# The last stage of an attention, mixture-of-experts and gated-convolution kernel: its order of work, its last stores and its filler matmuls

## The chip, the cores and the metric

The kernel runs on one core of one Trainium2 chip. A core has five engines, each with its own instruction queue that runs strictly in the order of the program: TensorE (PE, matmuls into PSUM), VectorE (DVE), ScalarE (ACT), GpSimd (POOL) and SyncE (SP, which here only issues DMA transfers). They meet through semaphores. The metric is the device time of one execution in microseconds (us). The kernel before takes 567.82 us, the median of 3 runs (566.81 to 569.35).

## The reference, cut to what matters

Three stages follow one another: windowed attention, a mixture of experts in which each token goes to one of 8 experts, and a gated convolution. The change lies in the last one and in the handover to it.

```python
def _moe2_ref(x, w_val, conv_w, w_out):          # x: 4 x 576 x 512, the experts' output
    xp = np.concatenate([np.zeros((B, K - 1, D)), x], axis=1)     # K = 5 taps, zero pads in front
    gate_pre = np.zeros((B, S, D))
    for k in range(K):
        gate_pre += conv_w[k][None, None, :] * xp[:, k:k + S, :]
    gate = 1.0 / (1.0 + np.exp(-gate_pre))
    val = x @ w_val
    return gate * val @ w_out
```

## The kernel before, in words

**Precision.** Every large matmul is done in three passes (`passes`, L1234): each operand is held as a rounded high part and a low part, the remainder, and high by high, high by low and low by high are added in PSUM. So each matrix that a matmul reads needs a cast (high) and a subtraction (low).

**The expert stage** walks over up to 25 tiles of 128 sorted tokens (ST = 25; 23 of them are in use with these inputs). DVE copies each finished tile out of PSUM into `y_sb` (`copy_y`, L990), and the tile is then stored to the DRAM tensor `y_sorted` by ACT's queue (`store_y`, L1141). SP waits for each landing in turn (L515) and counts it in `y_count`. The two tiles that are not in use are still copied and stored.

**The convolution stage** works on 4 batches of 576 tokens, transposed, so that the 512 channels lie on partitions in 4 chunks of 128. One step n of 16 is one chunk of one batch. In a step:

- POOL fetches rows of `y_sorted` by index into `y_rows` (`gather_y`, L729, 24 row tiles of 96 tokens in all).
- PE transposes row tiles (`transpose_rows`, L1463). ACT copies each out of PSUM to `cT` (L1176) and casts it to `cT_high` (L1177, both in `high_c`); DVE subtracts to get `cT_low` (`low_c`, L1028). The row tiles of the next batch are spread over the 4 steps of a batch by `c_tiles`: 2, 2, 1 and 1.
- PE multiplies by `w_val` (`value`, 24 matmuls of 288 columns).
- ACT does the first of 5 taps into `gate_acc` (`tap0`, L1185); DVE adds the four others (`tap`, L1040, one after the other, each waits for the one before); ACT takes the sigmoid into `gate` (L1192).
- DVE multiplies `gate` with the value in PSUM into `gated` (`apply_gate`, L1049); ACT casts that to `gT_high` (`high_gated`, L1197); POOL subtracts to get `gT_low` (`low_gated`, L738).
- PE multiplies finished batches by `w_out` (`project`, 12 matmuls of 512 columns, 18 of them in all, tau = 0 to 17), ACT copies the result out (`copy_out`, L1203), SP stores it. `c_outs` puts tau 0 to 8 into steps 5 to 13, tau 9 to 12 into step 15 and the rest behind it.

The order around this is written out by hand. `value(n)` waits for `apply_gate(n - 2)` (`gated_done`), since it writes into the same PSUM banks. The transposes of row tile i wait for `low_c(i - 2)` (`cT_split`) for the same reason. `project(tau)` waits until the low parts of all the batches that it reads are there (`g_split`). In steps 0 to 3 PE also issues 8 matmuls each whose result nobody reads (`keep_clock`, L1241, the filler matmuls).

At the start of the stage ACT waits for `pads_ready`: POOL zeroes the pads of `cT` (a memset, L754) after it has issued 8 row fetches. `cT` lies where weights lay before.

## Time and profile before

| what | us |
|---|---|
| median of 3 runs | 567.82 |
| the profiled execution | 568.9 |
| its span in the trace | 566.8 |
| convolution stage in it, from the first transposes to the end | 436.5 to 566.8 |
| of it, from the first value to the last project | 445.1 to 563.7 |

Busy time in the whole span: PE 544.1 us (96%), DVE 258.9 (46%), ACT 216.4 (38%), POOL 297.7 (53%). These are means over stages with different limits; what bounds the convolution stage is read from that stretch alone. Times of rows count from the start of the span. The difference of 2.1 us between the profiled execution and its span lies outside what the trace shows.

### The profile page before, as it was taken

The page shows a single profiled execution, that of the slowest core. Times are in us where ns is not written, and L with a number is a line of the kernel's source. Part 1 is how long each engine was busy: PE and PEld are TensorE (multiplying, and loading weights), DVE is VectorE, ACT ScalarE, POOL GpSimd, SP SyncE. Part 2 cuts the span into 40 slices and gives each one's busy share as a digit, 9 for nine tenths or more (in the row PEclk, how much of TensorE's full clock was granted, in tenths as well). Part 3 has the DMA queues.
Part 4 walks back from the last instruction along what each step waited for, and adds up shares of the span by engine and source line. Part 5 has one row for each costly group of instructions (what it writes and reads, how often), then busy time and mean ns, then how long its engine had stood idle before and what let it go on. Part 6 is the DMA issues. An engine that isn't in the chain of part 4 may idle for free.

```text
span 566.8 us, 10093 instructions
## 1 busy us (share of the span) xinstructions
PE 544.1 (96%) x3285; PEld 463.6 (82%) x3285; DVE 258.9 (46%) x849; ACT 216.4 (38%) x505; POOL 297.7 (53%) x212
## 2 busy tenths in 40 slices
PE   7999999988699999999999999999997899999997
PEld 4899999975588888888888888888886798999986
DVE  2777777768322122122112123112115599989700
ACT  3877777751121122122112112112114455654332
POOL 7227666001684789350789865988705335622210
PEclk9999999997899999999999999999998699999999
DMA  9778698138699969882676996797514411311012
GB/s 258 241 213 309 160 375 243 49 74 297 205 317 334 337 230 373 319 247 73 230 256 238 337 304 216 245 395 261 171 39 136 136 29 56 102 48 39 38 74 93
DMA packets 55316, 114.79 MB, mean 203 GB/s; under 512 B 9504, under 2 KB 17696, under 8 KB 54880
## 3 DMA queue, kind: packets, MB, share of 16 engines
q1 hardware_dynamic: 34624, 55.66, 29.5%
q0 software_dynamic: 13584, 45.37, 24.5%
q10 hardware_dynamic: 7056, 13.05, 6.9%
q8 instruction: 34, 0.56, 0.4%
q14 instruction: 18, 0.15, 0.1%
HBM read 90.65 MB, written 23.41 MB: 201 GB/s over the span
## 4 chain that ended last, share of the span: by engine, by line
PE 94%; DVE 2%; ACT 1%; issue 1%; DMA 1%; ACTq 0%; DVEq 0%; PEldq 0%; POOLq 0%
PE bank L1234 63%; PE bank L1255 8%; PE bank L1277 5%; PE bank L1400 4%; PE bank L1241 3%; PE bank L1264 3%; PE bank L1300 2%; PE bank L1371 2%; PE bank L1463 2%; PE bank L1289 1%; DMA x_in<-x_tokens,token_idx 1%; PE bank L1443 0%; ACT hidden L1136 0%; ACT h_high L1147 0%; DVE h_low L1000 0%
## 5 line engine op out<-in xcount | busy, mean ns | idle before, releaser
L617 POOL TENSOR_TENSOR w_low<-stage,w_high 128x2048 fp32r<-128x2048 f32 x28 | 129.0, 4610 | 20.1 <-DMA stage<-in_moe_w 9.2
L1083 ACT ACTIVATE probs<-shifted,negmax 96x128 f32<-96x128 f32 x192 | 66.5, 395 | 29.8 <-PE bank L1264 19.1
L1234 PE MATMUL bank<-w_high,x_high 128*128 x184 | 74.3, 404 | 1.7 <-DVE x_low L984 1.7
L1234 PE MATMUL bank<-w_high,h_high 128*128 x184 | 73.7, 401 | 0.0
L1234 PE MATMUL bank<-w_low,x_high 128*128 x184 | 72.4, 394 | 0.0
L1234 PE MATMUL bank<-w_high,x_low 128*128 x184 | 72.4, 393 | 0.0
L984 DVE TENSOR_TENSOR x_low<-bank,x_high 128x512 fp32r<-128x512 f32 x25 | 17.3, 691 | 120.0 <-ACT x_high L1130 120.0
L1234 PE MATMUL bank<-w_high,h_low 128*128 x184 | 71.9, 391 | 0.0
L1234 PE MATMUL bank<-w_low,h_high 128*128 x184 | 71.8, 390 | 0.0
L1130 ACT CAST x_high<-bank 128x512 fp32r<-128x512 f32 x25 | 14.7, 588 | 138.9 <-PE bank L1371 138.9
L1147 ACT CAST h_high<-bank 128x512 fp32r<-128x512 f32 x50 | 26.9, 590 | 103.3 <-PE bank L1400 97.5
L1040 DVE SCALAR_TENSOR_TENSOR gate_acc<-cT,convw,gate_acc 128x576 f32<-128x576 f32 x64 | 64.7, 1029 | 2.2 <-ACT gate_acc L1185 1.7
L990 DVE TENSOR_SCALAR y_sb<-bank,prob_slot 128x512 f32<-128x512 f32 x25 | 18.8, 750 | 97.4 <-PE bank L1234 97.4
L809 DVE CUSTOM_DVE_ANT_0 shifted<-bank,masks 96x128 f32<-96x128 f32 x192 | 44.2, 283 | 27.8 <-PE bank L1255 27.8
L1255 PE MATMUL bank<-kT,qT 128*96 128x256 f32 x192 | 54.1, 407 | 2.1 <-issue 2.1
L738 POOL TENSOR_TENSOR gT_low<-gated,gT_high 128x576 fp32r<-128x576 f32 x16 | 22.9, 1431 | 56.2 <-ACT gT_high L1197 56.2
L1234 PEld LDWEIGHTS bank<-w_high,x_high 128*128 128x128 f32 x184 | 34.9, 190 | 8.7 <-issue 2.0
L1234 PEld LDWEIGHTS bank<-w_high,x_low 128*128 128x128 f32 x184 | 35.0, 190 | 7.4
L1234 PEld LDWEIGHTS bank<-w_high,h_low 128*128 128x128 f32 x184 | 34.5, 188 | 7.4
L1234 PEld LDWEIGHTS bank<-w_low,x_high 128*128 128x128 f32 x184 | 35.0, 190 | 6.5
L595 POOL DMA_DIRECT2D w_high<-in_moe_w x21 | 15.9, 762 | 46.3 <-PE bank L1234 45.4
L1234 PEld LDWEIGHTS bank<-w_low,h_high 128*128 128x128 f32 x184 | 34.6, 188 | 6.6
(194 smaller groups left out, 1118.9 us busy)
## 6 DMA issues: line engine op xcount, KB each, us to landing
stage<-in_moe_w SPq DMA_DIRECT2D x32, 1024.0 KB, 7.5
w_high<-in_moe_w POOLq DMA_DIRECT2D x21, 1024.0 KB, 9.3
y_sorted<-y_sb ACTq DMA_DIRECT2D x25, 256.0 KB, 4.4
x_sorted<-gathered SPq DMA_DIRECT2D x21, 256.0 KB, 5.3
x_in<-x_sorted ACTq DMA_DIRECT2D x21, 256.0 KB, 4.3
vwin<-in_v POOLq DMA_DIRECT2D x3, 1560.0 KB, 9.7
out<-o_sb SPq DMA_DIRECT2D x18, 256.0 KB, 2.0
kT<-in_k POOLq DMA_DIRECT2D x24, 152.0 KB, 4.1
```

The source lines that it names most:

```text
L617: g.tensor_tensor(low, stage[:, c % 2, :], high.bitcast(F32), ALU.subtract).then_inc(split_done, 1)
L738: g.tensor_tensor(gT_low[:, c, at], gated[:, n % 2, :], gT_high[:, c, at].bitcast(F32), ALU.subtract).then_inc(g_split, 1)
L809: d.tensor_tensor_reduce(out=shifted[:, j % 2, u, :], in0=bank[0:QB, j % 2, u * KB:(u + 1) * KB], in1=masks[:, which, :], scale=-SCALE, sc ...
L984: d.tensor_tensor(x_low[:], bank[:, 0, :], x_high[:].bitcast(F32), ALU.subtract).then_inc(xin_split, 1)
L990: d.tensor_scalar(y_sb[:, tile % YB, :], bank[:, 5, :], prob_slot[:, tile:tile + 1], None, ALU.mult).then_inc(y_copied, 1)
L1040: d.scalar_tensor_tensor(acc, cT[:, bb % 2, c, which:which + SEQ], convw[:, c, which:which + 1], acc, ALU.mult, ALU.add).then_inc(taps_don ...
L1083: a.activation(probs[:, j % 2, u, :], shifted[:, j % 2, u, :], ACT.Exp, bias=negmax[:, j % 2, u:u + 1], scale=-1.0).then_inc(exp_done, 1)
L1147: a.copy(h_high[:, g * 512:(g + 1) * 512], bank[:, 3 + g, :]).then_inc(hid_high, 1)
L1234: ins = mm(dst, l, r, start=first and i == 0, stop=last and i == 2)
L1255: ins = mm(bank[0:QB, j % 2, w * 2 * KB:(w + 1) * 2 * KB], qT[:, b % 2, n, t * QB:(t + 1) * QB], kT[:, n, :, t * QB:t * QB + KB], start=Tr ...
L1277: ins = mm(bank[0:QB, 4 + j % 2, u * OUTC:(u + 1) * OUTC], probsT[:, j % 2, u * QB:(u + 1) * QB], vwin[:, b % 2, n, PW * i + u // 2, u % 2 ...
L1400: ins = tr(bank[:, 3 + kk // 4, (kk % 4) * 128:(kk % 4 + 1) * 128], hidden[:, kk * 128:(kk + 1) * 128], ident[:])
```

## The change

It touches four engines, and it adds no work and takes away only the 32 filler matmuls.

- PE: no filler matmuls. `value(n)` comes ahead of the transposes in every step (before, only in step 0).
- `c_tiles`: 2, 2, 2 and 0 row tiles in the 4 steps of a batch.
- DVE: `low_c` of the row tiles of step n - 1 stands right behind `apply_gate(n - 1)`; before, `low_c` of step n stood between the taps of step n.
- POOL: `low_gated` comes one step later, and waits in addition for the first DVE tap of the step it is in. The pads are zeroed before the row fetches, as soon as the tiles of the expert before the last are done.
- ACT: `tap0(n + 1)` and `high_gated(n - 1)` stand ahead of `high_c`, and so ahead of the sigmoid; the first `high_c` waits for the last expert tile, not for the pads, for which only `tap0(0)` waits.
- The stores of y tiles 23 and 24 go from ACT's queue to SP's, in the loop in which SP waits for each tile's landing.

```diff
         def c_tiles(n):
             bb, c = n // KD, n % KD
-            at = NQ * (bb + 1) + (0, 2, 4, 5)[c]
-            return range(at, at + (2, 2, 1, 1)[c]) if bb + 1 < BATCH else range(0)
+            at = NQ * (bb + 1) + 2 * c
+            return range(at, at + 2) if bb + 1 < BATCH and c < KD - 1 else range(0)
...
@@ SP @@
             for tile in range(ST):
+                if tile >= ST - 2:
+                    store_y(sp, tile)
                 sp.wait_ge(y_stored[tile % YB], 16 * (tile // YB + 1))
                 sp.sem_inc(y_count, 1)
...
@@ POOL: low_gated(n), then its program @@
                po.wait_ge(g_high_done, n + 1)
+                if n + 2 < C_STEPS:
+                    po.wait_ge(taps_done, (TAPS - 1) * (n + 2) + 1)
...
+            free_at = po.value_load(expert_end[0:1, EXPERTS - 2:EXPERTS - 1], min_val=1, max_val=ST)
+            po.wait_ge(tiles_done, free_at + 1)
+            settle(po)
+            g.memset(cT[:, :, :, 0:PAD], 0.0).then_inc(pads_ready, 1)
             batch_stored(0)
...
             po.wait_ge(tiles_done, ST + 1)
-            g.memset(cT[:, :, :, 0:PAD], 0.0).then_inc(pads_ready, 1)
             po.wait_ge(y_count, ST)
             free, t = NQ, YR
-            for n in range(C_STEPS + 1):
-                if n >= 1:
-                    low_gated(n - 1)
+            for n in range(C_STEPS + 2):
+                if n >= 2:
+                    low_gated(n - 2)
...
@@ DVE @@
                    tap(n, 1)
                 if n >= 1:
                     apply_gate(n - 1)
+                    for i in c_tiles(n - 1):
+                        low_c(i)
                 if n < C_STEPS:
-                    tap(n, 2)
-                    for i in c_tiles(n)[:1]:
-                        low_c(i)
-                    tap(n, 3)
-                    for i in c_tiles(n)[1:]:
-                        low_c(i)
-                    tap(n, 4)
+                    for which in range(2, TAPS):
+                        tap(n, which)
...
@@ ACT @@
-                tile_step(s // 2, s % 2, x_load=s + 2 < ST, x_next=s + 1 < ST)
-            store_y(ST - 1)
+                tile_step(s // 2, s % 2, x_load=s + 2 < ST, x_next=s + 1 < ST, y_before=s < ST)
...
-            act.wait_ge(pads_ready, 1)
+            act.wait_ge(tiles_done, ST + 1)
             for i in range(NQ):
                 high_c(i)
+            act.wait_ge(pads_ready, 1)
             tap0(0)
             for n in range(C_STEPS):
+                if n + 1 < C_STEPS:
+                    tap0(n + 1)
+                if n >= 1:
+                    high_gated(n - 1)
                 for i in c_tiles(n):
                     high_c(i)
-                if n + 1 < C_STEPS:
-                    tap0(n + 1)
                 sigmoid(n)
-                if n >= 1:
-                    high_gated(n - 1)
...
@@ PE @@
             for n in range(C_STEPS):
-                if n == 0:
-                    value(n)
+                value(n)
                 for i in c_tiles(n):
                     transpose_rows(i)
-                if n > 0:
-                    value(n)
-                if n < KD:
-                    keep_clock(wo_high, 8, 6)
                 for tau in c_outs[n]:
                     project(tau)
```

How the instructions stand on DVE from the end of the opening of the convolution stage (the last `low_c` and plain copy of the first batch) into its first steps. Before (L1040 is a tap, L1049 `apply_gate`, L1028 `low_c`, L1020 the plain copy):

```order
L1028 TENSOR_TENSOR cT_low<-bank,cT_high 128x4x96 x2
L1020 COPY cT<-bank 128x4x96
L1040 SCALAR_TENSOR_TENSOR gate_acc<-cT,convw,gate_acc 128x576 x2
L1028 TENSOR_TENSOR cT_low<-bank,cT_high 128x4x96
L1040 SCALAR_TENSOR_TENSOR gate_acc<-cT,convw,gate_acc 128x576
L1028 TENSOR_TENSOR cT_low<-bank,cT_high 128x4x96
L1040 SCALAR_TENSOR_TENSOR gate_acc<-cT,convw,gate_acc 128x576 x2
L1049 TENSOR_TENSOR gated<-bank,gate 128x576
```

Now, in the same place (the lines are shifted: L1053 is a tap, L1062 `apply_gate`, L1041 `low_c`, L1033 the plain copy):

```order
L1041 TENSOR_TENSOR cT_low<-bank,cT_high 128x4x96 x2
L1033 COPY cT<-bank 128x4x96
L1053 SCALAR_TENSOR_TENSOR gate_acc<-cT,convw,gate_acc 128x576 x5
L1062 TENSOR_TENSOR gated<-bank,gate 128x576
L1041 TENSOR_TENSOR cT_low<-bank,cT_high 128x4x96 x2
L1053 SCALAR_TENSOR_TENSOR gate_acc<-cT,convw,gate_acc 128x576 x4
```

The five taps at the head are the four of step 0 and the first of step 1; no `low_c` stands among the taps of step 0 any more, and in a later step the two `low_c` follow `apply_gate` ahead of the last three taps.

ACT, in step 4 and at the beginning of step 5, before (L1176 and L1177 are `high_c`, L1185 `tap0`, L1192 the sigmoid, L1197 `high_gated`, L1203 `copy_out`):

```order
L1176 COPY cT<-bank 128x4x96
L1177 CAST cT_high<-bank 128x4x96
L1176 COPY cT<-bank 128x4x96
L1177 CAST cT_high<-bank 128x4x96
L1185 ACTIVATE gate_acc<-cT,convw 128x576
L1192 ACTIVATE gate<-gate_acc 128x576
L1197 CAST gT_high<-gated 128x576
L1203 COPY o_sb<-bank 128x512
```

Now, in steps 4 and 5 (L1189 `tap0`, L1201 `high_gated`, L1180 and L1181 `high_c`, L1196 the sigmoid, L1207 `copy_out`):

```order
L1189 ACTIVATE gate_acc<-cT,convw 128x576
L1201 CAST gT_high<-gated 128x576
L1180 COPY cT<-bank 128x4x96
L1181 CAST cT_high<-bank 128x4x96
L1180 COPY cT<-bank 128x4x96
L1181 CAST cT_high<-bank 128x4x96
L1196 ACTIVATE gate<-gate_acc 128x576
L1207 COPY o_sb<-bank 128x512
```

`tap0` and the cast of the gated value have moved ahead of the four copies of the row tiles; the sigmoid now stands behind all of these.

## Rows read from the trace of the kernel before

**Rows 1.** Chain that ended last, from 440: start us, us, what.

```profile
445.11 5.39 PE bank L1234 x24
450.50 0.66 PE bank L1463 x8
...
454.13 3.21 PE bank L1234 x24
457.34 1.84 PE bank L1241 x8
...
475.48 6.00 PE bank L1234 x36
```

**Rows 2.** Busy us by stretch: length, PE, PEld, DVE, ACT, POOL, PEclk, DMA, GB/s.

```profile
434.00:436.00 2.00, 0.00 (x0) 0.00 (x0) 2.00 (x4) 1.93 (x3) 1.58 (x2) 1.00 0.65 148
436.00:440.00 4.00, 1.51 (x8) 1.25 (x8) 2.56 (x5) 2.06 (x6) 2.21 (x4) 0.53 0.90 246
...
445.00:450.00 5.00, 5.00 (x23) 5.00 (x23) 3.22 (x5) 1.28 (x3) 3.78 (x5) 0.51 0.59 165
...
481.30:563.70 82.40, 82.40 (x477) 72.55 (x475) 51.95 (x60) 36.24 (x65) 21.44 (x16) 1.00 0.18 65
```

**Rows 3.** Timeline of one DVE step with POOL: start us, us, instruction, idle before.

```profile
476.33 0.76 DVE L1049 TENSOR_TENSOR gated<-bank,gate 128x576 f32<-128x576 f32 x1
...
476.94 1.43 POOL L738 TENSOR_TENSOR gT_low<-gated,gT_high 128x576 fp32r<-128x576 f32 x1 [2.96 <-ACT gT_high L1197]
477.01 1.98 DVE L1040 SCALAR_TENSOR_TENSOR gate_acc<-cT,convw,gate_acc 128x576 f32<-128x576 f32 x1
...
478.91 0.55 DVE L1028 TENSOR_TENSOR cT_low<-bank,cT_high 128x384 fp32r<-128x384 f32 x1
479.38 0.80 DVE L1040 SCALAR_TENSOR_TENSOR gate_acc<-cT,convw,gate_acc 128x576 f32<-128x576 f32 x1
...
480.57 1.53 DVE L1040 SCALAR_TENSOR_TENSOR gate_acc<-cT,convw,gate_acc 128x576 f32<-128x576 f32 x2
...
482.12 0.76 DVE L1049 TENSOR_TENSOR gated<-bank,gate 128x576 f32<-128x576 f32 x1
```

**Rows 4.** Two lines by source: count, duration ns min/median/max, first and last start.

```profile
L1000 DVE TENSOR_TENSOR h_low<-bank,h_high x50: 678/686/693, 156.7 to 437.3; 128x512 fp32r<-128x512 f32 x50
...
L617 POOL TENSOR_TENSOR w_low<-stage,w_high x28: 4586/4608/4672, 162.1 to 406.8; 128x2048 fp32r<-128x2048 f32 x28
```

**Rows 5.** Timeline of ACT and DVE at the handover to the convolution stage.

```profile
434.72 0.33 ACTq L1141 DMA_DIRECT2D y_sorted<-y_sb  x1
...
436.07 1.07 ACT L1147 CAST h_high<-bank 128x512 fp32r<-128x512 f32 x2
436.62 2.37 ACTq L1141 DMA_DIRECT2D y_sorted<-y_sb  x2
...
439.08 0.48 ACT L1176 COPY cT<-bank 128x384 f32<-128x384 f32 x1 [1.95 <-POOL cT L754]
...
437.88 0.74 DVE L990 TENSOR_SCALAR y_sb<-bank,prob_slot 128x512 f32<-128x512 f32 x1
439.97 1.02 DVE L1028 TENSOR_TENSOR cT_low<-bank,cT_high 128x384 fp32r<-128x384 f32 x2 [1.35 <-ACT cT_high L1177]
```

**Rows 6.** Timeline of ACT in steps 0 and 4.

```profile
450.87 0.48 ACT L1176 COPY cT<-bank 128x384 f32<-128x384 f32 x1 [3.32 <-PE bank L1463]
...
452.35 0.81 ACT L1185 ACTIVATE gate_acc<-cT,convw 128x576 f32<-128x576 f32 x1
...
475.61 0.69 ACT L1192 ACTIVATE gate<-gate_acc 128x576 f32<-128x576 f32 x1 [2.35 <-DVE gate_acc L1040]
```

**Rows 7.** Ninth row fetch (POOL timeline); landing times: y_sb stores, then row fetches.

```profile
443.37 0.93 POOL L729 DMA_INDIRECT y_rows<-y_sorted,slot_idx  x1 [4.56 <-SPq L515]
...
DMA to landing us min/median/max: 2.0/4.4/10.2
...
DMA to landing us min/median/max: 2.9/3.1/5.7
```

More of the change, by code:

```diff
@@ L365, in load_raw, with store_y @@
             sp.dma_start(rows_of(stage[:, c % 2, :], width), raw_chunk(e, c)).then_inc(raw_loaded[c % 2], 16)
+        def store_y(eng, tile):
+            eng.wait_ge(y_copied, tile + 1)
+            eng.dma_start(ys_dram[tile * 128:(tile + 1) * 128, :], y_sb[:, tile % YB, :]
+                          ).then_inc(y_stored[tile % YB], 16)
         def settle(eng):
@@ L1137, in relu @@
                              ).then_inc(hidden_ready, 1)
-            def store_y(s):
-                act.wait_ge(y_copied, s + 1)
-                act.dma_start(ys_dram[s * 128:(s + 1) * 128, :], y_sb[:, s % YB, :]).then_inc(y_stored[s % YB], 16)
             def tile_step(half, parity, x_next=True, x_load=True, y_before=True):
@@ L1150, in tile_step @@
                 if y_before:
-                    store_y(s - 2)
+                    store_y(act, s - 2)
                 if x_next:
```

## The prediction

> **What bounds the kernel now.** I read the chain of waits first: from 445 us on it is almost nothing but PE, value, transposes, fillers and projects back to back [rows 1]. Busy time by stretch says the same: from the end of the first project (481.3) to that of the last PE is busy 82.40 of 82.40 us, while DVE has 51.95 and ACT 36.24 [rows 2]. So the time behind 481.3 is a fixed amount of PE work, and the change leaves that work as it is (8 row tiles are still to be transposed at that point in either order). The whole question is how early the first project can end. It ends at 475.48 + 6.00 = 481.48 [rows 1].
>
> Ahead of it lie steps 0 to 5. There PE has fillers, 1.84 us for each of four groups [rows 1], and next I looked at whether DVE would let PE go faster without them. One DVE step of two row tiles lasts from gate to gate, 476.33 to 482.12, 5.79 us [rows 3]. A PE step without fillers and projects is 3.21 us of value and 0.66 us for two transposes, 3.87 [rows 1]. **So without the fillers PE would only wait for DVE**, since value waits for the gate multiplication two steps back. What the removal brings hangs on what DVE gains.
>
> DVE loses time at one point in each step: the tap behind the gate starts 0.07 us after POOL's subtraction and takes 1.98 us, where two undisturbed taps take 1.55 together, 0.77 each [rows 3]. It is held until POOL's 1.43 us are over. The subtractions that read PSUM don't show this: all 50 of one kind in the expert stage took 678 to 693 ns, though POOL ran 28 subtractions of 4.6 us within that time [rows 4].
>
> **The change, part by part.**
>
> *The start.* ACT's first copy comes at 439.08; before it the queue was busy with the last two y stores, 436.62 + 2.37 = 438.99, and waited for the pads [rows 5]. Now ACT is free at 436.07 + 1.07 = 437.14. The next that is late is DVE's last y copy, 437.88 + 0.74 = 438.62. The first low subtraction moves from 439.97 to about there: 1.35 us earlier, and with it value(0), from 445.11 to 443.8.
>
> The clock may take part of that back. PE did nothing from 434 to 436, and the granted clock was then half (1.2 GHz) up to about 449.9, while value(0) ran [rows 2]. If the rise stays where it is, value(0) ends only 0.5 us earlier; if it comes earlier by more than the start, up to 2.2. I take 1.35, the rise moving with the work: value(0) ends at 445.11 + 5.39 - 1.35 = 449.15.
>
> *Step 0 to the first gate.* DVE's taps of step 0 no longer stop for a low subtraction that waits for value(0); the five taps that now stand together (5 x 0.77 = 3.9 us) run beside value(0). But the sigmoid now stands behind the row tiles' copies on ACT. The first copy followed value(0) by 450.87 - 450.50 = 0.37, the four copies took until 452.35, 1.48 [rows 6]. Sigmoid to gate is 476.33 - 475.61 = 0.72 [rows 3, 6]. The first gate starts at 449.15 + 0.37 + 1.48 + 0.72 = 451.7. DVE waits here, some 1.5 us.
>
> *Each DVE step* from gate to gate is now: gate 0.68, two low subtractions of 0.47, four taps of 0.77, so 0.68 + 0.94 + 3.08 = 4.70 us instead of 5.79 (starts to next starts, [rows 3]). POOL's subtraction starts with the gate and is over about 1.5 us later; gate and low subtractions cover 1.62 of that, and they read PSUM. In step 4, with no row tiles behind it, only the gate covers, and the tap is held until 1.5: 1.5 + 3.08 = 4.58. If the cover failed, each step would cost 1.98 - 0.77 = 1.2 more. The fifth gate starts at 451.7 + 3 x 4.70 + 4.58 = 470.4.
>
> *The first project* stands behind the two transposes of step 5. The second of them waits for the first low subtraction behind gate five and its partner: 470.4 + 0.68 + 0.47 + 0.55 = 472.1, then 0.1 of handover and 0.33 of transposes, 472.5. The low gated part that project needs is queued behind the tap at the head of that step and is over at about 471.9, so it hides. The project takes 6.00 - 3.21 = 2.79 [rows 1], to 475.3. The handovers that are new to the order (copies before the sigmoid with about 0.4 us to spare in a step, POOL waiting for a tap) I charge with 0.1 per step, 0.5 in all, from a bound of 0 to 0.4 per step: 475.8.
>
> By the Trainium skill, page "SBUF — State Buffer", section "Who interferes with whom", issue order decides which of DVE and GpSimd is held. If POOL came just behind a tap, it would be the one to wait, some 0.8 us, and the first project would start 0.2 us later than in my sum; no row here shows POOL held like this by a tap.
>
> *Stores by SP.* Nothing else is queued on ACT behind them any more. On SP each store now waits for the landing before it: tile 23 for 22, tile 24 for 23. That holds up only the count that releases row fetches 9 to 14, before at 443.37 [rows 7]. Tile 22's store is issued at 434.7 [rows 5]; three landings at the median of 4.4 us give 447.9; a fetch takes 0.9 and lands in 3.1, so 452 for row tile 8, which PE wants at about 453. Hidden, by one microsecond at the median. The memset costs 0.1 us on an idle POOL.
>
> *Two tiles a step* adds nothing in sum. After step 5 a PE step of value, project and transposes is 6.66 us, DVE's 4.7; PE sets the pace, and 82.4 us follow as before.
>
> **The sum.** 481.5 - 475.8 = 5.7 us earlier. On the profiled execution, 568.9 (span 566.8), that is 563.2; it lay 1.1 above the median of 567.82, which becomes **562.1**. The most there could be is 4 x 1.84 for fillers and 1.35 for the start, 8.7, if DVE never held PE.
>
> **Rivals.**
>
> *The clock falls in the new gaps.* Value(5) can start behind gate four, at about 466.6, and ends at 469.8; the transpose behind it waits until 471.6. PE stands 1.8 us, and the filler that kept it busy is gone. For: with 2 us of nothing from 434 on, the clock fell [rows 2]. Against: the gap is shorter and value stands right before it. Price: it took from 445.1 to 449.9 at full work to return, so some 4.3 us at half speed, 2.1 lost: 564.2; twice, 566.3.
>
> By the Trainium skill, page "TensorE: Matmul & The Clock Gate", "Part 4: PE-mode transpose", transposes don't count as PE work for the clock. The two transposes at the end of this gap would then lengthen it rather than end it, which speaks for this rival; the rows here can't separate it.
>
> *The block stays.* POOL's wait for the tap may release it late, or the gate's read of `gate` in SBUF may be held too. Then the three steps from gate one on cost 1.2 more and step 4 another 0.4, 4.0 in all: gain 1.7, 566.1. Against it speak the 50 subtractions with one operand in SBUF [rows 4].
>
> *Row tiles come late, and it is slower.* Two y stores in series, behind that of tile 22. Row tile 8 is late once the two together take longer than from 439.1 (434.7 + 4.4) to 449.0 (453 - 0.9 - 3.1), 9.9 us. The longest landing of a y store was 10.2 [rows 7]: two such give a delay of 10.5 and 572.6. It is slower than before once the two take over 15.6 us. Against: the long ones fell into stretches with weights loading; here the DMA share is 0.6 to 0.9 [rows 2] and falls when the fetches are through.
>
> *PE waits in the steps with projects.* The sigmoid stands behind copies that wait for PE's transposes. From the end of value(n): 0.37 + 1.48 + 0.72 + 0.68 + 0.94 = 4.2 to the low parts that free the banks for the next transposes; PE is there after 6.66. It decides only when handovers cost 2.4 more; each microsecond over it costs about 4 in the four such steps: 566.
>
> **How the numbers follow.** Forecast 0.56 (562.1, between 560.5 and 563.5 by the clock's rise and the handovers), clock falls 0.20, block stays 0.12, late row tiles 0.06, PE waits 0.06. Half a per cent is 2.8 us, about what a measurement of this kernel can tell from no change: faster means under 565.0. That is the forecast, nearly all of a single fall of the clock (0.17) and half of the last rival (0.03): 0.76. Between: a second fall 0.03, most of the block 0.11, the rest of the last, 0.02: 0.16. Slower: 0.08. The range, 560.3 to 566.3, takes in the clock and the block and leaves out late row tiles, half of the last rival and a little below.
>
> **What would show it.** Right: DVE steps of 4.7 us in steps 1 to 4 and no tap of 1.98 next to a gate with row tiles behind it; the first project ends near 475.8; PE fully busy from there, 82.4 us; ACT's first copy near 437.4. Wrong: half clock anywhere between 455 and 480; taps of 1.9 in these steps; PE idle with row fetches as the releaser; PE idle beyond step 6.

## The result and the profile after

The changed kernel takes **562.73 us**, the median of 6 runs (561.30 to 568.04), against 567.92 for the kernel before, run beside it (6 runs). The ratio is 0.9909, 95% interval 0.9883 to 0.9936: 5.2 us faster; 562.1 had been predicted. In a later set on another occasion (r0 below) the ratio was 0.9917 (0.9900 to 0.9934). The run of 568.04 left no trace; its mean granted clock, 0.969, lay below those of the other five (0.975 to 0.982), and where it lost its time stays open.

The profiled execution took 562.58, span 560.8. In it the expert stage ended later than in that of before: DVE's last y copy starts at 438.71 instead of 437.88 [rows 5]. I therefore count from that copy where two traces are compared. In the kernel before, the first project ended at 481.48 [rows 1], 43.6 us behind it. Now, in the chain of waits (start us, us, what):

```profile
444.45 4.17 PE bank L1239 x24
...
466.66 3.44 PE bank L1239 x24
470.10 1.69 issue
471.79 0.99 PE bank L1468 x8
472.78 6.02 PE bank L1239 x36
...
505.43 52.34 PE bank L1239 x276
557.79 0.59 ACT o_sb L1207
```

Value(0) is the first row and value(5) the second. Behind it PE stands 1.69 us, transposes the two row tiles of step 5, and runs the first project and the first half of value(6), 36 matmuls in 6.02 us. The project's 12 matmuls end 2.79 us into that, at 475.57: 36.9 us behind the y copy, 6.7 less than before. From there to the end of the last project (557.77) are 82.2 us, as before (481.48 to 563.70 [rows 2]). So all of the gain lies ahead of the first project, and none is given back behind it. Busy time by stretch (length, PE, PEld, DVE, ACT, POOL, granted clock, DMA share, GB/s):

```profile
436.00:440.00 4.00, 0.85 (x8) 0.71 (x9) 3.91 (x8) 3.14 (x6) 2.74 (x3) 0.96 0.76 231
440.00:446.00 6.00, 5.07 (x24) 4.28 (x25) 3.98 (x8) 2.68 (x6) 0.51 (x1) 0.50 0.40 123
446.00:450.00 4.00, 4.00 (x33) 4.00 (x33) 2.89 (x5) 2.46 (x5) 3.08 (x4) 0.94 0.48 121
450.00:455.00 5.00, 4.93 (x39) 4.63 (x38) 4.85 (x8) 4.21 (x9) 3.78 (x5) 1.00 0.47 139
...
475.60:558.40 82.80, 82.15 (x477) 72.60 (x475) 45.86 (x60) 35.71 (x64) 19.99 (x14) 1.00 0.17 61
```

The granted clock is half (1.2 GHz) from 440 to a little past 446, where it was half until about 449.9 before [rows 2]; from 450 on it is full (2.4 GHz). The last stretch reaches past the end of PE's work at 557.77; up to there, from 475.57, PE is busy 82.18 of 82.20 us. A DVE step with POOL's subtraction beside it, to be laid beside [rows 3] (timeline: start us, us, instruction, idle before):

```profile
456.10 0.76 DVE L1062 TENSOR_TENSOR gated<-bank,gate 128x576 f32<-128x576 f32 x1
456.23 1.42 POOL L748 TENSOR_TENSOR gT_low<-gated,gT_high 128x576 fp32r<-128x576 f32 x1
456.78 1.01 DVE L1041 TENSOR_TENSOR cT_low<-bank,cT_high 128x384 fp32r<-128x384 f32 x2
457.70 3.25 DVE L1053 SCALAR_TENSOR_TENSOR gate_acc<-cT,convw,gate_acc 128x576 f32<-128x576 f32 x4
460.97 0.76 DVE L1062 TENSOR_TENSOR gated<-bank,gate 128x576 f32<-128x576 f32 x1
```

POOL starts 0.13 us behind the gate and is over at 457.65, when the first tap begins. Gate and low subtractions are no longer for it (0.76, and 1.01 for two). The step lasts 4.87 us instead of 5.79. The handover (timeline; to be laid beside [rows 5] and [rows 7]):

```profile
437.89 0.48 ACT L1180 COPY cT<-bank 128x384 f32<-128x384 f32 x1
...
438.71 0.74 DVE L1003 TENSOR_SCALAR y_sb<-bank,prob_slot 128x512 f32<-128x512 f32 x1
439.37 1.01 DVE L1041 TENSOR_TENSOR cT_low<-bank,cT_high 128x384 fp32r<-128x384 f32 x2
...
439.53 3.48 SPq L371 DMA_DIRECT2D y_sorted<-y_sb  x2
...
445.49 0.91 POOL L737 DMA_INDIRECT y_rows<-y_sorted,slot_idx  x1 [5.99 <-issue]
```

The first low subtraction follows the y copy at once; the ninth row fetch comes 6.78 us behind the y copy's start, against 443.37 - 437.88 = 5.49 before.

### The profile page after: what moved, and what is told of

The parts are those of the page before. It is cut to its first block, busy times and chain, and to the rows that moved or that the text cites. A ratio compares the mean times of both kernels' runs of the same rounds, so it can differ in the third digit from the quotient of the medians.

```text
span 560.8 us, 10048 instructions
## 1 busy us (share of the span) xinstructions
PE 536.4 (96%) x3253; PEld 456.3 (81%) x3253; DVE 249.7 (45%) x849; ACT 217.7 (39%) x505; POOL 300.9 (54%) x212
## 4 chain that ended last, share of the span: by engine, by line
PE 91%; DVE 4%; issue 2%; ACT 2%; DMA 1%; DVEq 0%; PEldq 0%; ACTq 0%; POOLq 0%
PE bank L1239 61%; PE bank L1260 8%; PE bank L1282 5%; PE bank L1405 4%; PE bank L1269 3%; PE bank L1305 2%; PE bank L1376 2%; PE bank L1246 2%; PE bank L1294 1%; DVE gate_acc L1053 1%; PE bank L1468 1%; DVE cT_low L1041 1%; DMA x_in<-x_tokens,token_idx 1%; DVE gated L1062 1%; PE bank L1448 0%
## 5 line engine op out<-in xcount | busy, mean ns | idle before, releaser
L1153 ACT CAST h_high<-bank 128x512 fp32r<-128x512 f32 x50 | 26.9, 590 | 103.6 <-PE bank L1405 97.8
L1053 DVE SCALAR_TENSOR_TENSOR gate_acc<-cT,convw,gate_acc 128x576 f32<-128x576 f32 x64 | 54.5, 869 | 3.8 <-ACT gate_acc L1189 2.6
L737 POOL DMA_INDIRECT y_rows<-y_sorted,slot_idx x24 | 26.8, 1115 | 26.1 <-SPq L523 14.1
```

Source lines behind the costliest of these rows:

```text
L737: g.indirect_dma_start(out=y_rows[:, t % YR, :], out_offset=None, in_=ys_dram, in_offset=bass.IndirectOffsetOnAxis(ap=slot_idx[:, t:t + 1] ...
L1053: d.scalar_tensor_tensor(acc, cT[:, bb % 2, c, which:which + SEQ], convw[:, c, which:which + 1], acc, ALU.mult, ALU.add).then_inc(taps_don ...
L1153: a.copy(h_high[:, g * 512:(g + 1) * 512], bank[:, 3 + g, :]).then_inc(hid_high, 1)
```

## The experiments

Each kernel below was profiled once and timed in five rounds beside the kernel before (4 to 12 executions). "To copy-out" is the time from the start of DVE's last y copy to the start of the first output copy, which follows the first project; "first gate" counts from the same start. In the traces of before and e2 ACT started this copy 1.1 us behind the end of the project, and in e3 0.8; in all others it followed at once. So the step from 44.68 to 36.93 is 6.7 us of project and 1.0 of ACT.

| kernel | median us | ratio to before, interval | first gate | to copy-out |
|---|---|---|---|---|
| before | 567.92 | 1 | 17.11 | 44.68 |
| changed kernel | 562.73 | 0.9909, 0.9883–0.9936 | 12.52 | 36.93 |
| the same again (r0) | 564.11 | 0.9917, 0.9900–0.9934 | 13.00 | 39.86 |
| e1 fillers back | 565.38 | 0.9941, 0.9918–0.9965 | 13.24 | 40.60 |
| e2 before, without fillers | 567.74 | 0.9995, 0.9975–1.0016 | 16.10 | 43.62 |
| e3 low gated part early | 565.68 | 0.9959, 0.9936–0.9981 | 13.02 | 42.22 |
| e4 a tap behind the gate | 566.65 | 0.9972, 0.9949–0.9994 | 12.56 | 40.00 |
| e5 warm start | 563.48 | 0.9915, 0.9897–0.9933 | 13.17 | 37.59 |
| e6 stores by ACT | 565.16 | 0.9938, 0.9923–0.9952 | 13.89 | 39.85 |
| e8 warm start and filled gap | 563.48 | 0.9917, 0.9899–0.9936 | 12.57 | 37.39 |
| e7 stores not in series | 562.35 | 0.9887, 0.9867–0.9906 | 13.23 | 37.63 |
| e10 the same, gap filled | 561.88 | 0.9876, 0.9854–0.9898 | 13.03 | 37.48 |
| e9 the same, four banks | 560.23 | 0.9865, 0.9841–0.9889 | 10.53 | 35.84 |
| e11 the same, two fetches later | 561.21 | 0.9864, 0.9840–0.9888 | 10.69 | 35.09 |

The last y copy itself started between 436.64 and 439.79 in these traces, in work that no kernel here changes except for fillers at its very end; that spread of 3 us is part of every single time. In the later sets the kernel before took 567.82 (e1 to e4), 569.08 (r0, e5, e6, e8), 568.59 (e7, e10, e9) and 569.53 (e11): between sets the ratios are to be compared, not the medians. The intervals are 1.6 to 3 us wide and don't tell differences of 1 us apart; for these the traces decide.

**Fillers back (e1).** The changed kernel with the 32 filler matmuls in steps 0 to 3, as before.

```diff
                     transpose_rows(i)
+                if n < KD:
+                    keep_clock(wo_high, 8, 6)
```

> The changed kernel with the 8 filler matmuls put back into steps 0 to 3, behind the transposes. My theory: fillers cost time only where PE is slower than DVE. With them a PE step is 3.21 + 0.66 + 1.84 = 5.7 us, above the 4.87 us that a DVE step takes in the changed kernel, so PE sets the pace again: from the end of value(0) to the end of the first project 2.5 + 2 x 5.7 + 5.05 + 3.87 + 3.21 + 0.66 + 2.79 = 29.5 us, against 27.0 without: 2.5 us slower, about 565. Rival A, fillers as work on the path: 4 x 1.84 = 7.4 us slower, 570. Rival B, fillers pay for themselves by the clock: no slower, and half clock between 455 and 480 in the changed kernel but not here.

Measured 565.38; by the ratios 1.8 us slower than the changed kernel and 1.4 than r0, less than the 2.5 expected, and the intervals overlap. In the chain (first rows) PE runs without a gap, and on DVE (last two rows) the second and the third gate wait 0.88 us for the sigmoid:

```profile
455.53 3.19 PE bank L1239 x24
458.72 0.67 PE bank L1468 x8
459.38 1.88 PE bank L1246 x8
```

```profile
455.60 0.76 DVE L1062 TENSOR_TENSOR gated<-bank,gate 128x576 f32<-128x576 f32 x1 [0.88 <-ACT gate L1196]
...
461.33 0.76 DVE L1062 TENSOR_TENSOR gated<-bank,gate 128x576 f32<-128x576 f32 x1 [0.88 <-ACT gate L1196]
```

The step is 5.73 us: with the faster DVE steps PE and its fillers are the bound. From the first gate to the copy-out this trace takes 27.4 us, that of the changed kernel 24.4 and that of r0, which has two losses of its own (below), 26.9.

**Fillers out of the kernel before (e2).** Only the two lines of `keep_clock` go.

> The kernel before without its 32 filler matmuls, nothing else changed. My theory: no gain, within 0.5 us of the kernel before. The first project stands behind the fourth low gated part, which POOL ends at 478.4 in the trace of before, and PE reached that project at 478.5; DVE's steps of 5.5 to 5.8 us, which set this time, stay as they are. PE should then idle ahead of the first project and in steps 1 to 4. Rival A, fillers as work on the path: 5 to 7 us faster, as much as the whole change. Rival B, the clock falls in the gaps: 2 us slower for each fall, with half clock between 455 and 480.

Measured 567.74, ratio 0.9995: nothing. DVE's steps stay (469.96 to 475.75, 5.79 us), PE is idle for half of 465 to 470, and the granted clock falls:

```profile
469.96 0.76 DVE L1049 TENSOR_TENSOR gated<-bank,gate 128x576 f32<-128x576 f32 x1
470.64 1.97 DVE L1040 SCALAR_TENSOR_TENSOR gate_acc<-cT,convw,gate_acc 128x576 f32<-128x576 f32 x1
...
475.75 0.76 DVE L1049 TENSOR_TENSOR gated<-bank,gate 128x576 f32<-128x576 f32 x1
```

```profile
465.00:470.00 5.00, 2.27 (x14) 2.30 (x15) 4.94 (x7) 2.25 (x6) 3.56 (x3) 0.86 0.22 62
470.00:475.00 5.00, 4.15 (x26) 3.79 (x25) 5.00 (x7) 2.69 (x6) 2.68 (x2) 0.79 0.23 72
```

In the trace the copy-out is 1.1 us earlier than before, but all of that lies ahead of the first gate, where value(0) took 4.44 us instead of 5.39 because the clock rose earlier (at about 448).

So the two parts are worth 0.3 us (e2) and about 3 us (e1, with the earlier start) alone, and 5.2 together. Each removes one of two bounds of nearly the same length; the fillers' time is only to be had once DVE is faster.

**The low gated part without its wait (e3),** and a step earlier, as in the kernel before; the rest as changed.

```diff
-                if n + 2 < C_STEPS:
-                    po.wait_ge(taps_done, (TAPS - 1) * (n + 2) + 1)
...
-            for n in range(C_STEPS + 2):
-                if n >= 2:
-                    low_gated(n - 2)
+            for n in range(C_STEPS + 1):
+                if n >= 1:
+                    low_gated(n - 1)
```

> The changed kernel with POOL's subtraction where it was: low_gated(n - 1) in step n, with no wait for a tap. My theory: the subtraction starts when ACT has cast the gated value, about 1.45 us behind the start of the gate, when gate and low subtractions (1.6 us) are nearly over, and holds the next tap until 2.9: each DVE step 1.2 us longer, 6.1 instead of 4.87, four steps up to the first project of which one was held 0.8 already: about 4 us slower, 566.7. Taps of about 2 us in every step. Rival A, the longer taps of before came from something else than POOL: no change of the time. Rival B, only the fillers mattered: no change either.

```profile
456.13 0.76 DVE L1060 TENSOR_TENSOR gated<-bank,gate 128x576 f32<-128x576 f32 x1
457.67 1.42 POOL L746 TENSOR_TENSOR gT_low<-gated,gT_high 128x576 fp32r<-128x576 f32 x1 [1.51 <-ACT gT_high L1199]
457.73 4.41 DVE L1051 SCALAR_TENSOR_TENSOR gate_acc<-cT,convw,gate_acc 128x576 f32<-128x576 f32 x4
462.16 0.76 DVE L1060 TENSOR_TENSOR gated<-bank,gate 128x576 f32<-128x576 f32 x1
```

POOL now starts 1.54 us behind the gate, just ahead of the taps, and the four take 4.41 instead of 3.25: 1.16 a step, as expected, in all three such steps. From the first to the fifth gate it takes 23.30 instead of 19.24 us. Of these 4.1 us about 2.9 reached the median (565.68 against 562.73, or 0.0050 of the ratio).

**A tap behind the gate (e4).** Here POOL is released as in the change, but DVE's cover is taken away:

```diff
                     apply_gate(n - 1)
+                if n < C_STEPS:
+                    tap(n, 2)
+                if n >= 1:
                     for i in c_tiles(n - 1):
                         low_c(i)
                 if n < C_STEPS:
-                    for which in range(2, TAPS):
+                    for which in range(3, TAPS):
```

> The changed kernel with one tap moved up on DVE: gate, tap, then the two low subtractions, then the last two taps. POOL's subtraction still starts with the gate. My theory: what matters is that DVE reads PSUM while POOL subtracts. The gate alone covers 0.68 of 1.5 us, so the tap behind it is held 0.8 us in each of the three steps with row tiles: DVE steps of 5.6 instead of 4.87, and the low subtractions come 1.6 us later in the step of the first project: 2.4 + 1.6 = 4 us slower at the first project, about 566; at least 2.4 us slower, 565. Rival, it is enough that the subtraction comes a step later: no change, taps of 0.82 everywhere.

```profile
457.87 2.06 DVE L1053 SCALAR_TENSOR_TENSOR gate_acc<-cT,convw,gate_acc 128x576 f32<-128x576 f32 x1
457.88 1.42 POOL L748 TENSOR_TENSOR gT_low<-gated,gT_high 128x576 fp32r<-128x576 f32 x1
...
463.97 1.38 DVE L1053 SCALAR_TENSOR_TENSOR gate_acc<-cT,convw,gate_acc 128x576 f32<-128x576 f32 x1
```

The tap takes 2.06 us in the step in which POOL starts together with it, because the row fetches ahead of it ended only then (0.69 behind the gate), and 1.38 to 1.47 in the others, where POOL started with the gate; undisturbed it is 0.81. Measured 566.65, as expected. Up to the fifth gate the trace is 1.7 us longer than that of the changed kernel, and behind it another 1.4, where the low subtractions that the project's transposes wait for now stand behind a held tap. Together with e3 this shows what does the work: not the later start as such, but that what DVE does beside POOL's 1.42 us is a gate and two subtractions that read PSUM. That the operand in PSUM matters, and not something else in which they differ from a tap, no run here separates.

**The same kernel again (r0).**

> The changed kernel itself, run beside the next three. My theory: 562 to 563, and in its trace full clock from 455 to the end, or, if the gap of 1.7 us ahead of the first project's transposes ends in a fall of the clock this time, the first project about 2 us later. Rival (the first measurement was lucky): 565 or more.

Measured 564.11, ratio 0.9917, as before within the interval, but this execution's way to the first copy-out was 2.93 us longer: 0.5 up to the first gate, 0.9 in step 2 and 1.5 in the first project. Two of these are rows:

```profile
456.92 0.76 DVE L1062 TENSOR_TENSOR gated<-bank,gate 128x576 f32<-128x576 f32 x1
457.26 0.91 POOL L737 DMA_INDIRECT y_rows<-y_sorted,slot_idx  x1 [0.30 <-DVE gate_acc L1053]
458.19 1.43 POOL L748 TENSOR_TENSOR gT_low<-gated,gT_high 128x576 fp32r<-128x576 f32 x1
458.52 4.16 DVE L1053 SCALAR_TENSOR_TENSOR gate_acc<-cT,convw,gate_acc 128x576 f32<-128x576 f32 x4
```

POOL was still issuing the eighth of the row fetches that stand ahead of the first low gated part, so this came 1.27 us behind the gate instead of 0.13, and ran into the taps: 4.16 for four. And PE (chain, then busy time by stretch):

```profile
471.82 1.69 issue
473.52 0.98 PE bank L1468 x8
474.50 7.55 PE bank L1239 x36
```

```profile
476.00:477.00 1.00, 1.00 (x3) 0.78 (x3) 1.00 (x2) 0.60 (x1) 0.30 (x1) 0.50 0.32 127
```

Behind the same gap of 1.69 us the granted clock fell to half and the project with its value took 7.55 instead of 6.02. The trace of e6 has this too (7.56); those of the changed kernel, e5 and e7 have the gap and no fall, and e4 has a gap of 2.68 us there and none.

**A warm start (e5):** eight fillers ahead of the opening's transposes and eight behind the second of them.

```diff
                         pe.sem_inc(tiles_done, 1)
+                        if s == ST - 1:
+                            keep_clock(wo_high, 8, 6)
...
             for i in range(NQ):
+                if i == 2:
+                    pe.wait_ge(hidden_ready, ST)
+                    keep_clock(wo_high, 8, 1)
                 transpose_rows(i)
```

> The changed kernel with 8 filler matmuls while PE waits behind the last expert tile and 8 more behind the first two transposes of the convolution stage, where PE idles 2.6 and 1.9 us. My theory: the clock then doesn't fall at the handover; transposes of 0.44 us a pair's half faster and value(0) at 0.133 instead of up to 0.267 us a matmul, 3.2 us instead of 4.2 to 5.4: the first gate comes 1 to 2 us earlier and with it the end, 560.5 to 561.5. Rival A, the start does not set the end: no change. Rival B, the fillers run past the waits they stand in (8 at 0.23 are 1.84 us): 0.5 us slower.

Not met: 563.48, no different from r0 in the same set (564.11). The clock fell all the same, later (0.50 from 444 to 446).

**Warm start and six fillers behind value(5) (e8).** The edit is e5's, and in the steps:

```diff
                 value(n)
+                if n == KD + 1:
+                    keep_clock(wo_high, 6, 6)
```

> The kernel of the warm start with 6 more fillers behind value(5), in the gap of 1.7 us ahead of the transposes of step 5, which they fill with 1.4 us. My theory: no work is moved, so its trace with full clock is that of the warm start to 0.2 us; what it can bring is that no execution loses 2 us to a fall of the clock there: median 0 to 0.5 us lower than the warm start, 560 to 561.5. Rival, the gap never matters: the same time.

Not met: 563.48. Every stretch of this trace from 436 on has a granted clock of 1.00, and still the first gate came no earlier than in the changed kernel (12.57 against 12.52):

```profile
447.46 4.11 DVE L1053 SCALAR_TENSOR_TENSOR gate_acc<-cT,convw,gate_acc 128x576 f32<-128x576 f32 x5 [1.01 <-ACT gate_acc L1189]
451.59 0.76 DVE L1062 TENSOR_TENSOR gated<-bank,gate 128x576 f32<-128x576 f32 x1
```

DVE's five taps of the opening end at 451.57, so with a fast value(0) they are what is late next. At full clock the opening sets the first gate, 12.5 us behind the y copy; with a slower value(0), as in r0, e7 and e10, it comes 13.0 to 13.2 behind.

**Stores by ACT (e6):** tiles 23 and 24 are stored by ACT's queue again.

```diff
-                if tile >= ST - 2:
-                    store_y(sp, tile)
...
+            store_y(act, ST - 1)
```

> The changed kernel with the last two y stores back on ACT's queue. My theory: ACT waits again for DVE's last y copy before its first copy of the convolution stage; the first low subtraction comes 1.3 us later against that last y copy, and so does the end: about 1.3 us slower, 564, as far as the clock's phase at the handover lets it through. The count that releases row fetches comes 1 to 2 us earlier than with SP. Rival, the stores in series on SP cost more than they give: 1 us faster.

```profile
440.11 0.48 ACT L1179 COPY cT<-bank 128x384 f32<-128x384 f32 x1 [1.95 <-DVE y_sb L1001]
...
441.00 1.02 DVE L1039 TENSOR_TENSOR cT_low<-bank,cT_high 128x384 fp32r<-128x384 f32 x2 [1.35 <-ACT cT_high L1180]
```

The first low subtraction starts 2.08 us behind the y copy (438.92) instead of 0.66. 565.16 against r0's 564.11: 1.05 us (0.0021 of the ratio), near the expected 1.3, with overlapping intervals. The two traces reach the copy-out equally late (39.85 and 39.86), both with a fall of the clock: e6 lost 0.9 up to the first gate, r0 0.9 in step 2 behind row fetches that began 7.54 us behind the y copy (446.58) instead of 5.95. So in one execution SP's stores can cost as much as they bring.

**Stores not in series (e7).** SP issues both stores first and waits for landings afterwards.

```diff
-                if tile >= ST - 2:
-                    store_y(sp, tile)
+                if tile == ST - 3:
+                    store_y(sp, ST - 2)
+                    store_y(sp, ST - 1)
```

> Changed kernel with one edit: SyncE issues the stores of y tiles 23 and 24 together, as soon as they are copied, and waits for the landings of 22, 23 and 24 afterwards; in the changed kernel it waits for each landing before it issues the next store. My theory: in some executions of the changed kernel the eight row fetches 9 to 16, which stand ahead of the first low gated part on POOL's queue, end only behind the second gate (457.2 against a gate at 456.1 to 456.5), so that the low gated part comes 0.8 to 1.3 us behind that gate and DVE's tap is held once, 0.4 to 0.9 us. With two landings in parallel the ninth fetch comes 2 to 3 us earlier (about 443 instead of 445.5 to 446.6), the fetches are over at about 454, the low gated part starts with the gate in every execution, and no tap next to a gate with row tiles behind it exceeds 0.9 us. Time: 0 to 0.9 us under the changed kernel, ratio 0.990 to 0.9915. Rival: the held tap has another cause (the handover from ACT's cast to POOL); then it can appear here too, and the time is that of the changed kernel.

```profile
452.71 1.19 POOL L738 DMA_INDIRECT y_rows<-y_sorted,slot_idx  x1 [0.30 <-PE bank L1469]
455.70 1.42 POOL L749 TENSOR_TENSOR gT_low<-gated,gT_high 128x576 fp32r<-128x576 f32 x1 [1.80 <-DVE gate_acc L1054]
```

The eighth fetch is over at 453.9 and POOL waits 1.80 us for DVE, not the other way round; no tap next to a gate with row tiles is held. The ninth fetch came 5.93 us behind the y copy, not about 4 as expected: 0.9 to 1.6 better than in series, not 2 to 3. The median of 562.35 lies where it was expected, the ratio of 0.9887 below the expected 0.990 to 0.9915; its interval overlaps those of the changed kernel and of r0, so no gain is shown.

**With the gap filled (e10):** e7 and the six fillers of e8.

> The kernel with the two stores not in series and, in addition, six filler matmuls behind value(5), in PE's gap of 1.7 us ahead of the transposes and the first project. My theory: in some executions of the changed kernel the granted clock falls behind this gap (474.5 to 482, 7.55 us for a project with a value instead of 6.02), in others not (6.02). The fillers take about 1.4 us of the gap, the clock stays, every execution has a first project with value near 6.0 us. From the start of the last y copy to the first copy-out: about 37.0 us in every trace (changed kernel 36.9 and 39.9). Time 0 to 2.4 us under the changed kernel: 561 to 562.5, ratio 0.987 to 0.990. Rival: the fall hits few executions, or the fillers hold the transposes: the same time as the changed kernel or 0.3 us more.

The clock stayed full at the gap, project and value took 6.00; 561.88 and 37.48. But e7 had no fall there either, so this run shows no price for the fall; that it is prevented rests on the four traces with these fillers, all without a fall, against two of five with the bare gap of 1.69 us. That is too few to call it shown.

**Four banks (e9).** The first batch's row tiles use four PSUM banks instead of two; the stores of e7, the fillers in the gap and fillers at the handover (eight, and four behind row tile 3) are there as well.

```diff
-            return i % 2 + (6 if i < NQ else 0)
+            return (6, 7, 0, 1)[i % 4] if i < NQ else i % 2
...
-                if i >= 2:
+                back = 4 if i < NQ else 2
+                if i >= back:
```

> The kernel with the two stores not in series and the fillers behind value(5), and in addition four PSUM banks instead of two for the six row tiles of the first batch, so that the transposes of row tile 2 don't wait for the low subtraction of row tile 0; eight filler matmuls at the handover and four behind row tile 3 keep PE at work there. My theory: the opening of the convolution stage is three round trips from PE to ACT to DVE of about 2.5 us each because there are two banks. With four, only the copies' own time (ACT 0.93 a row tile) and the landing of row tile 5 at about 440 are left: the first tap starts 2.5 to 3.5 us earlier against the last y copy, DVE sets the pace up to the first project, and the first copy-out comes as much earlier: from the start of the last y copy to it about 34 us instead of 37. Time 559 to 560.5, ratio 0.984 to 0.987. Rival: ACT and DVE or the landings hold the opening; less than 1 us gained.

```profile
443.82 4.12 DVE L1054 SCALAR_TENSOR_TENSOR gate_acc<-cT,convw,gate_acc 128x576 f32<-128x576 f32 x5 [1.01 <-ACT gate_acc L1190]
447.97 0.76 DVE L1063 TENSOR_TENSOR gated<-bank,gate 128x576 f32<-128x576 f32 x1
...
453.18 0.91 POOL L738 DMA_INDIRECT y_rows<-y_sorted,slot_idx  x1 [0.30 <-DVE gate_acc L1054]
454.11 1.44 POOL L749 TENSOR_TENSOR gT_low<-gated,gT_high 128x576 fp32r<-128x576 f32 x1
454.45 4.16 DVE L1054 SCALAR_TENSOR_TENSOR gate_acc<-cT,convw,gate_acc 128x576 f32<-128x576 f32 x4
```

The five taps start 6.38 us behind the y copy (437.44) instead of 8.32, 1.9 earlier where 2.5 to 3.5 were expected, and the first gate 10.53 instead of 13.0 to 13.2 with e10 and e7: 2.6 us. Four banks without the handover fillers were not run, but e8, with two banks and the clock full as here, has its first gate at 12.57: so about 2.0 us are due to the banks. Of the 2.6, 0.9 went back in step 2, where the earlier gates met the same row fetches: 4.16 for four taps, as in r0. Net 1.7 of the expected 2.5 to 3.5; 560.23, within the expected range.

**Two fetches later (e11):** e9, and GpSimd issues the seventh and eighth fetch behind the first low gated part.

```diff
-                free += len(c_tiles(n)) if n < C_STEPS else 0
+                free += len(c_tiles(n - 1)) if 1 <= n <= C_STEPS else 0
```

> The kernel with four banks, with one edit on GpSimd: the seventh and eighth of the eight row fetches that stand ahead of the first low gated part, and every later pair, come one step later, so that six instead of eight stand ahead of it. My theory: in the kernel with four banks the opening became 2.6 us shorter up to the first gate, and 0.9 of it was given back in step 2, where the eighth fetch (453.18 + 0.91) ended only behind the second gate (452.85), the low gated part came 1.26 us behind that gate and DVE's tap behind the low subtractions was held (four taps 4.16 instead of 3.25 us). With six fetches GpSimd waits for the second gate and not the other way round: four taps 3.25 in every step with row tiles, gate to gate 4.87 in steps 1 to 3, first copy-out 34.9 to 35.0 us behind the start of the last y copy (35.84 with four banks, 37.6 with only the stores changed). Time 559.0 to 559.8, ratio 0.983 to 0.986. Rival: the row tiles fetched later come late to the transposes of step 5 or later, PE waits for a landing there, and nothing is gained or it is slower.

All steps with row tiles are now 4.87, no tap is held, and the way to the copy-out is 35.09, 0.75 less than e9. The median does not show it, 561.21 where 559.0 to 559.8 were expected, nor does the ratio, 0.9864 against 0.9865. The y copy came 1.2 us later in this trace (438.62), and the rounds can't separate 0.8. Either of e9 and e11 beats the changed kernel by 0.4 to 0.5% in the ratio, though the intervals of e9 and e11 just touch that of the changed kernel.

A variant with the old split of row tiles (2, 2, 1, 1) in the new order was not tried: `tap0(4)` would stand on ACT ahead of the copy of row tile 11, for which it waits. So "two tiles a step" belongs to ACT's new order and has no price of its own. Nor have value's place ahead of the transposes and the earlier zeroing of the pads, which no run undoes alone.

## Why the prediction was right, step by step

**What bounds it.** Right. PE's work behind the first project is the same 82 us, and the fillers alone bring nothing (e2).

**The start, 1.35 us.** Right: the first low subtraction stands 0.66 behind the y copy instead of 2.09 [rows 5], 1.43 us. With ACT's stores alone (e6) it stands at 2.08 again; 1.05 us of that reached the median, within overlapping intervals.

**Value(0) and the clock.** Taken at 5.39 us; it took 4.17, within the bounds given. The clock fell later (at 440 instead of about 436) and rose earlier. In r0, e7 and e10 it took 4.65 to 4.88. This was worth 0.5 to 1.2 us that the sum did not have.

**The first gate.** 451.23 is 2.61 behind the end of value(0); predicted were 0.37 + 1.48 + 0.72 = 2.57. The wait of some 1.5 us that the prediction left DVE here was gone:

```profile
447.03 4.12 DVE L1053 SCALAR_TENSOR_TENSOR gate_acc<-cT,convw,gate_acc 128x576 f32<-128x576 f32 x5 [1.01 <-ACT gate_acc L1189]
```

The five taps end at 451.15, 0.08 ahead of the gate, since value(0) ended earlier than assumed; a still faster value(0) would have brought hardly anything (e8).

**The DVE step.** Predicted 4.70, measured 4.87. The mechanism is right (e3, e4); a term was mis-sized. I took 0.77 a tap from a pair of which one followed a low subtraction [rows 3]. Four that wait for one another take 3.25, 0.82 each: 0.5 us over three steps. Step 4: 4.58 predicted, 4.62 measured.

**The first project.** Fifth gate to the project's end: 5.1 us (470.47 to 475.57), predicted 475.3 - 470.4 = 4.9. The 0.5 us charged for handovers did not show.

**The stores by SP.** Row tile 8 was not late for PE (its transposes start at 452.55, right behind value(1)). But the later count had a price of another kind, which the prediction missed: I followed the fetch to the row tile that PE wants, and not the fetches to what stands behind them on POOL. There the first low gated part is queued, since it comes a step later behind eight fetches (9 to 16) and not the six that I counted, and in r0 that cost 0.9 us.

**The sum.** Counted from the y copy, the first project came 6.7 us earlier in the profiled execution; predicted were 5.7. Value(0) gave 1.2 more, the handovers 0.5 more, the taps 0.5 and the project 0.2 less. Other executions lose up to 2.9 of it, as r0 did, to value(0), to the fetches and to the clock in the gap. The median's 5.2 us is so between the two, and its closeness to the prediction owes something to errors of both signs.

**The rivals.** *The clock falls in the new gaps*: it does, in some executions, for 1.53 us instead of 2.1 (half clock in r0 for about 3.4 us, from 475.2 to 478.6, instead of 4.3). The prediction chose between fall and no fall; the kernel has both. A gap of 1.69 us followed by 0.98 us of transposes led to a fall in two traces and to none in three; 2.68 us in e4 led to none. By the Trainium skill, page "TensorE: Matmul & The Clock Gate", "Part 4: PE-mode transpose", transposes don't count as busy PE for the clock in the same way as other matmuls; no run here shows whether that lengthens this gap. *The block stays*: not for its reason; POOL's wait for a tap releases it within 0.13 us. In step 2 it stays partly, 0.4 to 0.9 us, when the fetches are late. *Late row tiles* and *PE waits beside projects* did not come: the trace names nothing that PE waits for between 476 and 558.

## What to carry to other kernels

When a filler or another stopgap is to go, first ask what will set the pace without it; here it paid only together with the change that made the next engine faster. Where two engines get in each other's way, put beside the one what doesn't meet it, rather than moving the wait, and follow everything that is queued ahead of the operation that now has an appointed time. When a term rests on one pair of instructions, look whether in the new order they still stand beside the same neighbours.

## What the runs showed of the hardware

- A tap with both large operands in SBUF is held until POOL's subtraction is over: 1.9 to 2.06 us when both start together, 1.38 to 1.47 when POOL is 0.7 ahead, 0.81 alone. Gate and low subtraction, with one operand in PSUM, took 0.76 and 0.55 beside it. The Trainium skill, page "SBUF — State Buffer", section "Who interferes with whom", says just this of operations with two SBUF inputs and with one; the trace agrees.
- The effect may go the other way too: a row fetch's issue on POOL took 0.91 us, but 1.20 to 1.41 in three of the eight from 445.49 to 454.73 in the changed kernel and 1.17 to 1.46 in five of eight in r0, all beside DVE's taps. Eight took 10.7 and 11.6 us by this; at 0.91, with 0.30 between them, they would take 9.4 and in r0 be over ahead of the second gate. Two other fetches beside taps took 0.92 and 0.97, so that the taps are the cause is only argued from the times.
- The same gap of 1.69 us on PE led to half the granted clock in two traces (r0, e6) and not in three others; the longer one of e4 did not.
